# Expert layer of an attention, MoE and FFN kernel: weights made stationary, one tile of 416 tokens for each expert

### What is the reference?

```python
def _moe_ref(x, w_gate, w_noise, noise, w1, w2):        # x (1536, 512), w1 (8, 512, 1024), w2 (8, 1024, 512)
    noisy_logits = x @ w_gate + np.log1p(np.exp(x @ w_noise)) * noise
    top2 = np.argpartition(-noisy_logits, 2, axis=1)[:, :2]
    top2_l = np.take_along_axis(noisy_logits, top2, axis=1)
    ...                                                  # top2_w: softmax over the two
    for e in range(E):
        for k in range(2):
            mask = top2[:, k] == e
            h = np.maximum(x[mask] @ w1[e], 0.0)
            out[mask] += top2_w[mask, k, None] * (h @ w2[e])
```

### What does the change do?

TensorE now holds the weights (128 by 128 blocks) still, and up to 416 tokens of one expert move past them. There is one tile for each expert, and seven spare tiles for tokens beyond 416; these run under a test (`over`) and are skipped when no expert has so many. A tile is gathered by four indirect DMAs of 104 rows straight to SBUF, with no spill and reload. The hidden values come out transposed already, so the transposes of h go; x is transposed in 4 times 4 blocks and y in 4 times 4 blocks. The code of the eight tiles is written out without loops or registers. For each of eight slices of 128 hidden units TensorE does the up matmuls of the next slice and the down matmuls of this one. ScalarE and VectorE also write each y block; stores of the spare tiles' rows are filled with copies of y.

GpSimd splits nothing between expert 0's last chunk and the table; then come four gathers, all eight chunks of expert 1 with the next four gathers after the first of them, and for each later expert four gathers and eight chunks. The second-layer chunks come first (`LATER`), each as soon as its space is free (`release`).

```diff
-    NTL = 2 * N // P + E - 1
+    TM = 416
+    JB = 4
+    PB = TM // JB
+    TILES = E + (2 * N - E) // TM
+    COLS = TILES * JB
...
+        LATER = (4, 5, 6, 7, 0, 1, 2, 3)
+        order = [(b, c) for b in range(2) for c in range(8)]
+        order += [(b, c) for b in range(2, E + 1) for c in LATER]
+        order += [(E + 1, c) for c in range(8)]
+        staged_as = {bc: n for n, bc in enumerate(order)}
+
+        def split_by(block, c):
+
+            return LEAD + staged_as[block, c] + 1
+
+        def w1_split(t):
+            return split_by(t, 3)
+
+        def w2_split(t, f):
+            return max(split_by(t, 4 + f // 2), split_by(t, 3))
...
             for c in range(4, 8):
                 split_chunk(0, c)
-            for c in range(5):
-                split_chunk(1, c)
             pool.wait_ge(s_table, 1)
...
+            def gather_x(t):
+                if t >= 2:
+                    pool.wait_ge(s_xT, DC * (t - 1))
+                for j in range(JB):
+                    col = t * JB + j
+                    nc.gpsimd.indirect_dma_start(out=xg[:, t % 2, j], out_offset=None, in_=x_dram[:, :],
+                                                 in_offset=bass.IndirectOffsetOnAxis(ap=gather_i[:, col:col + 1].bitcast(U32), axis=0)
+                                                 ).then_inc(s_xg[t % 2], 16)
+
+            def release(t, c):
+
+                if c >= 4:
+                    pool.wait_ge(s_dn, FC * t + 2 * (c - 4) + 2)
                 else:
-                    split_chunk(*n)
-            *ends, used = [pool.value_load(table[0:1, 32 + e:33 + e]) for e in range(E)]
-            for block in range(2, E + 1):
-
-                pool.wait_ge(s_tile, ends[block - 2] + LEAD)
-                pool.sem_inc(s_slot, 1)
-                pool.wait_ge(s_slot, block - 1)
-                for c in range(8):
-                    split_chunk(block, c)
+                    pool.wait_ge(s_h, FC * (t + 1))
+
+            gather_x(0)
+            for c in range(8):
+                split_chunk(1, c)
+                if c == 0:
+                    gather_x(1)
+            for t in range(2, E):
+                gather_x(t)
+                for c in LATER:
+                    release(t - 2, c)
+                    split_chunk(t, c)
...
+            over(E)
+            for c in LATER:
+                release(E - 2, c)
+                split_chunk(E, c)
+            release(E - 1, 0)
+            split_chunk(E + 1, 0)
...
+            def transpose_x(t, c):
+
+                if c == 0:
+                    pe.wait_ge(s_xg[t % 2], 16 * JB * (t // 2 + 1))
+                at_least(pe, s_xlo, DC * t + c)
+                for j in range(JB):
+                    mm = nc.tensor.transpose(psT[:, 0, j * PB:(j + 1) * PB], xg[:, t % 2, j, c * P:(c + 1) * P], ident[0:PB, 0:PB])
+                mm.then_inc(s_xT, 1)
+
+            def hidden_up(t, f):
+
+                base = t % 2 * 2 * BLOCK
+                if f == 0:
+                    pe.wait_ge(s_xhi, DC * (t + 1))
+                    pe.wait_ge(s_xlo, DC * (t + 1))
+                    if t < E:
+                        pe.wait_ge(s_split, w1_split(t))
+                    else:
+                        pe.wait_ge(s_osplit, 8 * (t - E + 1))
+                at_least(pe, s_hlo, FC * t + f - 1)
+                for c in range(DC):
+                    for n, (w, x) in enumerate(((0, xT_hi), (BLOCK, xT_hi), (0, xT_lo))):
+                        at = base + w + c * F + f * P
+                        mm = nc.tensor.matmul(psS[:, 0, f % 2, 0:TM], W[:, at:at + P], x[:, t % 2, c],
+                                              start=c == 0 and n == 0, stop=c == DC - 1 and n == 2)
+                mm.then_inc(s_h, 1)
+
+            def hidden_down(t, f):
+
+                base = t % 2 * 2 * BLOCK + BLOCK // 2
+                if f == 0:
+                    at_least(pe, s_ya, 2 * t)
+                    at_least(pe, s_yd, 2 * t)
+                if t < E:
+                    pe.wait_ge(s_split, w2_split(t, f))
+                pe.wait_ge(s_hhi, FC * t + f + 1)
+                pe.wait_ge(s_hlo, FC * t + f + 1)
+                for d in range(DC):
+                    for n, (w, h) in enumerate(((0, hT_hi), (BLOCK, hT_hi), (0, hT_lo))):
+                        at = base + w + f * DM + d * P
+                        mm = nc.tensor.matmul(y_bank[d][:, 0:TM], W[:, at:at + P], h[:, f % 2],
+                                              start=f == 0 and n == 0, stop=f == FC - 1 and n == 2)
+                mm.then_inc(s_dn, 1)
+
+            def transpose_y(t, j):
+
+                pe.wait_ge(s_ya, 2 * (t + 1))
+                pe.wait_ge(s_yd, 2 * (t + 1))
+                n = JB * t + j
+                at_least(pe, s_yba, (n + 1) // 2)
+                at_least(pe, s_ybd, n // 2)
+                for d in range(DC):
+                    mm = nc.tensor.transpose(psT[0:PB, 1, d * P:(d + 1) * P], yT[:, d, j * PB:(j + 1) * PB], ident[:])
+                mm.then_inc(s_yT, 1)
+
+            def expert_tile(t, joined):
+
+                for f in range(FC):
+                    if f + 1 < FC:
+                        hidden_up(t, f + 1)
+                    elif joined:
+                        hidden_up(t + 1, 0)
+                    hidden_down(t, f)
+                    if t and t < E and f < JB:
+                        transpose_y(t - 1, f)
+                    if joined and 3 <= f < 3 + DC:
+                        transpose_x(t + 1, f - 3)
+                if not joined:
+                    for j in range(JB):
+                        transpose_y(t, j)
...
+            link(V.scalar_tensor_tensor(spilled[:], ranks, float(TM), base_f[:, 1:2].to_broadcast([P, TT, E]), ALU.is_ge, ALU.mult))
+            link(V.tensor_tensor(place[:], ranks, spilled[:], ALU.add))
...
+            V.tensor_tensor(tile_is, iota_round[:, None, :].to_broadcast([P, 2 * TT, COLS]),
+                            slot_c[:, 0, :, None].to_broadcast([P, 2 * TT, COLS]), ALU.is_equal).then_inc(s_route, 1)
...
+            def low_h(t, f):
+
+                dve.wait_ge(s_hhi, FC * t + f + 1)
+                at_least(dve, s_dn, FC * t + f - 1)
+                V.scalar_tensor_tensor(hT_lo[:, f % 2], psS[:, 0, f % 2, 0:TM], 0.0, hT_hi[:, f % 2].bitcast(F32),
+                                       ALU.max, ALU.subtract).then_inc(s_hlo, 1)
+
+            def take_y(t):
+
+                dve.wait_ge(s_dn, FC * (t + 1))
+                at_least(dve, s_yT, JB * t)
+                for d in (1, 3):
+                    V.tensor_copy(yT[:, d], y_bank[d][:, 0:TM]).then_inc(s_yd, 1)
+
+            def rows_y(t, j):
+
+                dve.wait_ge(s_yT, JB * t + j + 1)
+                dve.wait_ge(s_ys, LEAD + 16 * JB * t)
+                at_least(dve, s_fill, 16 * JB * min(t, TILES - E))
+                V.tensor_copy(y_sb[:, j], psT[0:PB, 1]).then_inc(s_ybd, 1)
...
+            def high_h(t, f):
+
+                act.wait_ge(s_h, FC * t + f + 1)
+                at_least(act, s_dn, FC * t + f - 1)
+                A(hT_hi[:, f % 2], psS[:, 0, f % 2, 0:TM], ACT.Relu).then_inc(s_hhi, 1)
+
+            def take_y(t):
+
+                act.wait_ge(s_dn, FC * (t + 1))
+                at_least(act, s_yT, JB * t)
+                for d in (0, 2):
+                    A(yT[:, d], y_bank[d][:, 0:TM], ACT.Copy).then_inc(s_ya, 1)
+
+            def rows_y(t, j):
+
+                if j % 2 == 0:
+                    act.wait_ge(s_yT, JB * t + j + 1)
+                    act.wait_ge(s_ys, LEAD + 16 * JB * t)
+                    at_least(act, s_fill, 16 * JB * min(t, TILES - E))
+                    A(y_sb[:, j], psT[0:PB, 1], ACT.Copy).then_inc(s_yba, 1)
+                    act.wait_ge(s_yba, JB // 2 * t + j // 2 + 1)
+                else:
+                    act.wait_ge(s_ybd, JB // 2 * t + j // 2 + 1)
+                act.dma_start(ys_blocks[JB * t + j], y_sb[:, j]).then_inc(s_ys, 16)
+                if t + E < TILES:
+                    act.dma_start(ys_blocks[JB * (t + E) + j], y_sb[:, j]).then_inc(s_fill, 16)
```

More of the change, by code:

```diff
@@ L162, in attention_moe_ffn @@
[L162 to L173 removed]
+            slot_f = tmp(c, "slot_f", [P, 2, 2, TT])
@@ L497, in _ @@
                 gather_y(T)
-            for c in range(8):
+            for c in range(1, 8):
+                release(E - 1, c)
                 split_chunk(E + 1, c)
@@ L641, in _ @@
                     pe.wait_ge(s_hot, j // (TT // 2) + 2)
[L642 removed]
+                last = nc.tensor.matmul(psM[0:PB, 256:256 + COLS], row_hot[:, j], tile_hot[:, j], start=j == 0, stop=j == 2 * TT - 1)
             last.then_inc(s_index, 1)
[L646 to L653 removed]
@@ new lines, in over @@
+            def over(t):
+                if t == TILES:
+                    return
+                with pe.If(used > t):
+                    for c in range(DC):
+                        transpose_x(t, c)
+                    hidden_up(t, 0)
+                    expert_tile(t, False)
```

(80 more changed lines are left out.)

317 lines of the change are left out of this document (112 added, 205 removed).

### What did one profiled run look like?

One profiled execution on the slowest core, in us unless ns is written; L12 is line 12 of the kernel. 1 busy time (PEld: TensorE's weight loads), 2 busy tenths in 40 slices (PEclk: granted clock), 3 DMA queues, 4 the chain that ended last, 5 costly groups with the idle time before them and its releaser, 6 DMA issues.

```text
span 1035.6 us, 15081 instructions
## 1 busy us (share of the span) xinstructions
PE 920.9 (89%) x4789; PEld 746.9 (72%) x4790; DVE 428.7 (41%) x756; ACT 348.8 (34%) x616; POOL 416.7 (40%) x247
## 2 busy tenths in 40 slices
PE   3699999999975389969999999999389999999998
PEld 3566666666643368858888888888279999999996
DVE  4567776677535812212222222222354333333222
ACT  1576677666734011111111111111223232323222
POOL 1222110000028585799594857689695001000000
PEclk8899999999998589989999999999789999999999
DMA  7444653356014279744352525245432011000000
GB/s 161 114 123 110 159 137 85 94 138 168 1 76 162 81 254 343 242 151 155 112 165 94 162 81 172 89 154 162 134 130 82 21 51 38 33 0 0 31 1 31
DMA packets 73237, 116.45 MB, mean 112 GB/s; under 512 B 31920, under 2 KB 33968, under 8 KB 73200
## 3 DMA queue, kind: packets, MB, share of 16 engines
q1 hardware_dynamic: 60592, 86.61, 28.0%
q0 software_dynamic: 4400, 14.42, 4.8%
q10 hardware_dynamic: 8208, 14.95, 4.4%
HBM read 73.49 MB, written 23.59 MB: 94 GB/s over the span
## 4 chain that ended last, share of the span: by engine, by line
PE 73%; DVE 7%; POOL 7%; DMA 6%; SPq 2%; issue 2%; ACT 2%; POOLq 0%; ACTq 0%; DVEq 0%
PE psS L726 13%; PE psT L683 12%; PE psS L667 11%; PE psS L741 9%; PE psV L565 6%; PE psT L554 4%; PE psV L741 4%; PE psS L543 4%; POOL W L433 3%; POOL W L431 2%; DMA x_sb<-x_dram,gather_i 2%; DVE W L796 2%; PE psS L692 2%; PE psM L530 2%; DMA staged<-in_moe_w 2%
## 5 line engine op out<-in xcount | busy, mean ns | idle before, releaser
L431 POOL TENSOR_TENSOR W<-staged,ones_col 128x1024 fp32r<-128x1024 f32 x80 | 152.7, 1909 | 167.9 <-DMA staged<-in_moe_w 103.8
L433 POOL TENSOR_TENSOR W<-staged,W 128x1024 fp32r<-128x1024 f32 x80 | 192.8, 2410 | 6.3
L667 PE MATMUL psS<-W,xT_hi 128*128 x448 | 144.4, 403 | 2.0 <-DVE xT_lo L969 2.0
L726 PE MATMUL psS<-x2T_hi,W 128*128 (+1 forms) x512 | 134.0, 343 | 1.6 <-DVE x2T_lo L987 1.6
L683 PE MATMUL psT<-W,hT_hi 128*128 x448 | 124.5, 410 | 9.2 <-POOL W L433 9.2
L802 DVE TENSOR_REDUCE neg_max<-psS 128x1 f32<-128x768 f32 x96 | 91.6, 954 | 48.9 <-PE psS L543 48.0
L1038 ACT ACTIVATE prob<-psS,exp_arg 128x768 f32<-128x768 f32 x96 | 95.5, 994 | 32.8 <-DVE exp_arg L805 32.7
L543 PE MATMUL psS<-W 128*128 128x384 f32 x384 | 93.4, 366 | 10.7 <-DMA W<-k_hi 9.3
L726 PEld LDWEIGHTS psS<-x2T_hi,W 128*128 128x128 f32 x512 | 94.5, 191 | 6.8 <-issue 2.0
L683 PEld LDWEIGHTS psT<-W,hT_hi 128*128 128x128 f32 x448 | 81.2, 191 | 24.7 <-issue 9.4
L1047 ACT ACTIVATE probT<-psT 128x768 f32<-128x768 f32 x96 | 78.1, 813 | 61.0 <-PE psT L554 59.5
(11 more groups left out here) (170 smaller groups left out, 1295.2 us busy)
## 6 DMA issues: line engine op xcount, KB each, us to landing
staged<-in_moe_w SPq DMA_DIRECT2D x64, 512.0 KB, 3.5
xs_dram<-x_sb SPq DMA_DIRECT2D x31, 256.0 KB, 4.8
x_in<-xs_dram ACTq DMA_DIRECT2D x29, 256.0 KB, 2.7
ys_dram<-y_sb ACTq DMA_DIRECT2D x28, 256.0 KB, 2.4
W<-q_hi SPq DMA_DIRECT2D x32, 192.0 KB, 3.4
W<-k_hi SPq DMA_DIRECT2D x32, 192.0 KB, 3.7
staged<-in_moe_w_in SPq DMA_DIRECT2D x8, 512.0 KB, 3.6
staged<-in_moe_w_out SPq DMA_DIRECT2D x8, 512.0 KB, 3.4
```

Of the source, the lines that this page charges most:

```text
L431: nc.gpsimd.tensor_tensor(W[:, at:at + CH], staged[:, n % 2], ones_col[:].to_broadcast([P, CH]), ALU.mult).then_inc(s_whi, 1)
L433: nc.gpsimd.tensor_tensor(W[:, at + BLOCK:at + BLOCK + CH], staged[:, n % 2], W[:, at:at + CH].bitcast(F32), ALU.subtract).then_inc(s_spli ...
L667: mm = nc.tensor.matmul(psS[:, 0, half], x[:, c * P:(c + 1) * P], W[:, bass.ds(slot + (w + c * F + half * 512), 512)], start=c == 0 and n ...
L726: mm = nc.tensor.matmul(psS[:, 0, f % 2, 0:GN], W[:, at:at + P], x[:, bass.ds(buf + c * GN, GN)], start=c == 0 and n == 0, stop=c == DC - ...
```

### How fast was the old version?

| quantity | value |
|---|---|
| runs | 1028.92, 1032.14, 1033.4 us; median 1032.14 |
| profiled execution, its time and its span | 1037.7 and 1035.6 us |
| TensorE busy | 920.9 us, 89% of the span |
| VectorE, ScalarE, GpSimd busy | 428.7, 348.8 and 416.7 us |
| granted TensorE clock, mean | 0.953 of full speed (2.4 GHz) |
| data moved | 116.45 MB, 112 GB/s |
| 448 + 224 matmuls up (L667), mean length | 403 and 397 ns |
| 512 + 256 matmuls of the FFN (L726), mean length | 343 and 340 ns |

### What did the forecast say?

The prediction took TensorE to bound the expert stage and VectorE's chain the part ahead. Against the profiled 1037.7 us: -8.5 (table) + 10.0 (start) - 46.3 (stage) + 5.2 (tail) = 998.1, less 5.6: 993 us, range 983 to 1009.

### Did it help?

The edit saved 2.9% of the run time.

The changed kernel takes 1001.71 us in the median (999.31 to 1001.94, 4 runs) against 1031.02 us for the kernel before on the same chip: a ratio of 0.971, 95% interval 0.9682 to 0.9738. It is faster by 29 us. The forecast was 993 us in a range of 983 to 1009.

A forecast was written before the change was run, and what follows sets the result against it.

The forecast's parts named there:

- the case in which all its steps hold: The forecast's main case, chance 0.74: 984 to 1001 us, its range from start, tail and a matmul price of 0.185 to 0.195.
- Index chain: VectorE's small operations ahead of the experts, slowed by GpSimd: 7.5 us gained there, the table 8.5 us earlier.
- the ranks: TensorE's ranking behind `either`, 2.9 us, formerly hidden by slow `gate` operations; now `place` waits until 3.0 us behind `either`.
- Start: From table to first up matmul: four gathers, then four x steps of 2.2 us; 17.0 us instead of 7.04.
- Price of a matmul: Expert stage: a matmul's time follows its columns, 0.190 us for 416, in all 292 us for 1536.
- The step that failed: Expert stage: ScalarE's and VectorE's work is hidden behind a slice's 4.56 us of matmuls; stage of 318.7 us.
- the second rival: New matmuls take 0.233 us whatever their columns: stage 66 us longer, 1059 us; half of it 1026; chance 0.05.
- Weights: GpSimd needs 39.6 us for each later expert, TensorE 40.0; with 10 us of slack TensorE doesn't wait.
- The rival in which weights come late: Chunks every 6.1 us: 87 us late, 1079 us, chance 0.04; milder, every 4.7: 8 late, 1001, chance 0.09.
- Tail: From the last expert's end to the first FFN matmul: about 25 us, 5.2 more than before.
- The wait of 9.2 us before: In the kernel before, TensorE's wait in the expert stage, ascribed to expert 1's weights, with a cold clock behind it.
- From the profile to the median: Last step of the sum: the median lies 5.6 us below the profiled execution, so 998.1 becomes 992.5 us.

The follow-up runs named there:

- a faster TensorE: The changed kernel with tiles of 400 tokens and x turned one slice earlier: 988.86 us, ratio 0.958.
- the last experiment: The kernel before, with bounds stated for eight loads of table values, profiled a second time: 1029.17 us, span 1027.4.
- the two banks: The fastest version (400 tokens, x earlier, one chunk ahead) with the first expert's four x steps alternating between two PSUM banks: 984.29 us, ratio 0.9526.

### Why was the prediction right, and where it was off?

The direction, the order of size and the mechanisms held: 1001.7 us lie in the range of 983 to 1009, though just above the 984 to 1001 that the prediction gave for the case in which all its steps hold. By its own steps, with the profiled execution of the kernel after:

- **Index chain.** Forecast 8.5 us earlier, measured 12.4 (347.4 against 359.85). `spread` to `either` gained 7.75 (forecast 7.5), the ranks then held up VectorE for 1.2 us as worked out, `tile_is` took 1.66 (1.6). The index matmuls took 4.4 us (5.3), and 2.9 us came from the stages ahead, 2.0 of them from the cast, which had not been looked at: that part is luck.
- **Start.** 17.2 us from table to first up matmul, forecast 17.0; one x step 2.19 us, forecast 2.2.
- **Price of a matmul.** 0.189 us, forecast 0.190. x transposes took 0.36 for four instead of 0.44.
- **The step that failed.** "a slice has 4.56 us of matmuls ... `hT` is wanted only after the next 12 + 12 matmuls": this cover was checked for h and for y, not for x. The fourth x step stands in slice 6, and what follows it is the next expert's first up matmuls, which wait for its low part. That is 1.5 us at each of seven changes, 10.5 us that the sum lacked. The stage was 325.6 us: 318.7 + 10.5 for this, - 1.4 for the price, - 2.2 for the transposes. Moving the step one slice earlier gave 9.0 us back. The prediction's own sign would have misled here. It said that a period toward 42 us without waits for W means the second rival, a price by weight loads; the period was 41.15 us without such waits, and the price was as forecast.
- **Weights.** TensorE never waited for W, as forecast; GpSimd's period was 40.4 us, forecast 39.6. Gathers cost 1.30 us each instead of 1.25, which is 0.2; the rest is GpSimd's waits for staged chunks, 2.9 us in six, which the prediction took as hidden. In the run without them (x one slice earlier) the period is 39.8. The rival in which weights come late is real but lay beyond this kernel: with slower splits it cost 23 us, and with a faster TensorE it took 5 of 18 us.
- **Tail.** 26.7 us, forecast 25.2; a y round is 1.5 us and not 1.2.
- **The wait of 9.2 us before.** The prediction ascribes it to expert 1's weights. They were expert 2's, split only after all 31 gathers (423.8 to 460.1 us, see the last experiment). The sum doesn't depend on it, but it says what removed the wait: now only eight gathers are issued ahead of expert 1's last seven chunks and four ahead of each later expert's.
- **From the profile to the median.** The forecast took 5.6 us off because the profiled execution of before lay that far above the median. But against the second profile the excess was 5.3 us at the weight wait (later weights and the cold clock behind) and 2.9 us in the FFN, and the sum had already taken the weight wait and its cold clock away. Without that step the sum is 998.1 us; measured were 1001.9 in the profiled execution.

The errors partly cancel: + 10.5 (x step) + 5.6 (the offset) + 1.5 (tail) - 3.9 (table earlier than forecast) - 3.6 (price, transposes) - 0.7 (FFN) is 9.4 us, against 9.2 measured. So the forecast came this near because the table, 3.9 us earlier than forecast, made up for a part of the x step.

### What carries over to other kernels?

When a step is placed at the end of a loop body, look for who reads it first in the next body; a cover of a whole slice for most of the steps says nothing about the last one. A producer that is nearly as slow as its consumer lives on its start: count that start in us, since every gain on the consumer's side eats it (two edits of 9 us gave 13). And an excess of the profiled execution over the median can belong to a place; look for it before it is carried over to a kernel in which this place is gone.

The fastest version here has tiles of 400 tokens, x turned one slice earlier and one chunk of expert 1 split in the gap ahead of the index chain: 984.4 us, ratio 0.9536 (0.9518 to 0.9554). With the two banks in addition it is the same, 984.3 us. In the expert stage GpSimd sets its time, with a period of 40.0 to 41.6 us, which is up to 1.8 above the 39.8 seen without waits for staged chunks.

### What did the runs show of the hardware?

Beside GpSimd's splits, which read and write SBUF, some of VectorE's small operations took up to ten times as long: `noisy` with two SBUF sources 2.38 us against 0.26, and with a single source the casts `w_parts` 1.84 against 0.20 and `one` 1.93 against 0.22, and `pair_w` (L911) 1.86 against 0.17. This is a wait and not a slower rate: each ends just behind the GpSimd instruction beside which it began (in the kernel before `noisy` at 335.00 and the split at 334.89, `either` at 343.62 and 343.50, `w_parts` at 307.28 and 307.23 us). A chain of dependent small operations can so pay up to one GpSimd instruction for each.

The Trainium skill (SBUF — State Buffer, section "Who interferes with whom") names both kinds, two SBUF inputs and copies or casts in a two-port mode; the traces agree on which operations waited, though the mode itself is in no trace. VectorE's operations with a PSUM source were not slowed (`hT_lo` took 0.58 to 0.59 us in all 64 cases, most of them beside splits), nor were `top` and `top_i`.
